# Banded attention and two expert mixtures on one core: output transposes behind the products with values, and one low part earlier

### What is the reference?

```python
scores = scale * q @ k.T + bias            # 2 x 8 heads, 768 tokens, head size 64
scores = where(keep, scores, -1e9)         # keep: one of the first 8 keys, or the last 96
a = softmax(scores)
x = (a @ v)                                # -> 1536 x 512
# first mixture, 8 experts, F = 1024
do_compute = x @ w_skip > 0
e = argmax(x @ w_gate)
x = x + where(do_compute, gate * (relu(x @ w1[e]) @ w2[e]), 0)
# second mixture, 4 experts, F = 1024
out = sum_e p[:, e] * (relu(x @ w1[e]) @ w2[e])
```

### Which lines change?

The output transposes are issued behind the product with values in each turn. Behind the loop the last transposes of probabilities come first, the last two products stand together before the logits, and one and two unread products are issued around the last output transposes. VectorE copies the last probabilities before the first low part of the expert weights, and normalises before the second. In the first step of the second mixture one of the two low parts of the output weights is made within the step.

```diff
--- before.py
+++ after.py
@@ -1355,11 +1355,11 @@
                         head_bias(2 + n)
                     if i == 4 and n == NB - 2:
                         token_rows()
-                unit_low(0, 0)
                 if not by_act(NU_ - 1):
                     probs_out(NU_ - 1)
+                unit_low(0, 0)
+                normalise(NB - 1, 1)
                 unit_low(0, 1)
-                normalise(NB - 1, 1)
                 add_logits(NB - 1)
                 dve.wait_ge(lg_add, NB)
             with dve.Else():
@@ -1711,7 +1711,7 @@
                                   xs_f[:, p, 1, 3:7, :].rearrange("p a c -> p (a c)"),
                                   xs[:, p, 0, 3:7, :, :].rearrange("p a k c -> p (a k c)").bitcast(F32), ALU.subtract).then_inc(s_lo, 1)

-            def step(m, half, b):
+            def step(m, half, b, begin=False):
                 def add(item, slot, f, copies):

                     dve.wait_ge(copied, by_step(m, half, b, 6, copies + f + 1))
@@ -1728,6 +1728,9 @@
                     add(2, 0, f, 0)
                 for f in range(2):
                     hidden(part[:, 0, f, :], f, 0, 1 + f)
+                if begin:
+
+                    w2_low(0, 0, 0, 1)
                 for f in range(2):
                     add(6, 0, f, 4)
                 for f in range(2):
@@ -1751,9 +1754,7 @@
                 for half in range(2):
                     begin = first and not half
                     if begin:
-                        step(m, half, 0)
-
-                        w2_low(0, 0, 0, 1)
+                        step(m, half, 0, True)
                         w2_low(0, 0, 1, 0)
                         outputs(m, half, 0, 0, True)
                         x2_low(3)
@@ -1916,20 +1917,22 @@
                         fill(*filled(u))
                     if u >= 1:
                         probs_T(u - 1)
-                    if n and i in (0, 3):
-                        outputs_T(n - 1, i // 3)
                     if n and i in (1, 4):
                         logits(n - 1, i // 3)
                     if u >= 2:
                         pv(u - 2)
+                    if n and i in (0, 3):
+                        outputs_T(n - 1, i // 3)
                     if u < 2:
                         unread((3, 7)[u])
+                probs_T(NU_ - 1)
                 outputs_T(NB - 1, 0)
-                probs_T(NU_ - 1)
                 pv(NU_ - 2)
+                pv(NU_ - 1)
                 logits(NB - 1, 0)
-                pv(NU_ - 1)
+                unread(1)
                 outputs_T(NB - 1, 1)
+                unread(2)
                 logits(NB - 1, 1)
             with pe.Else():
                 pe.wait_ge(ld_small, 48)
```

### What does the profiler show before the change?

The page is one execution under the profiler, slowest core; times in us unless marked ns, Lnnn a source line. Parts: engine busy times, 40 slices in busy tenths (PEclk is TensorE's granted clock), DMA queues, the critical chain, the costliest instruction groups (busy, mean ns, idle before and its releaser), DMA issues.

```text
span 752.9 us, 11214 instructions
## 1 busy us (share of the span) xinstructions
PE 732.4 (97%) x4155; PEld 647.2 (86%) x4156; DVE 462.2 (61%) x923; ACT 324.7 (43%) x585; POOL 86.8 (12%) x123
## 2 busy tenths in 40 slices
PE   7999998799999999999999999999999999999996
PEld 4988888487888979899898898998989989899895
DVE  6766765899989876633753752654474285265442
ACT  4665655488988634322341340522333134043130
POOL 4101000126336500000000000000000000000203
PEclk9999999799999999999999999999999999999999
DMA  9869951799977210200110030030011002000102
GB/s 156 181 163 277 250 170 37 267 388 381 336 252 107 71 57 1 80 33 1 57 56 2 1 113 0 1 111 0 0 56 56 0 6 106 0 0 0 56 28 84
DMA packets 85969, 74.11 MB, mean 98 GB/s; under 512 B 52642, under 2 KB 58788, under 8 KB 85924
## 3 DMA queue, kind: packets, MB, share of 16 engines
q1 hardware_dynamic: 81924, 64.97, 28.6%
q0 software_dynamic: 3456, 8.43, 4.4%
q10 hardware_dynamic: 544, 0.13, 0.1%
HBM read 67.19 MB, written 6.33 MB: 98 GB/s over the span
## 4 chain that ended last, share of the span: by engine, by line
PE 92%; DVE 4%; ACT 1%; issue 1%; DMA 1%; POOLq 0%; DVEq 0%; POOL 0%; SPq 0%
PE ps L2190 34%; PE ps L2156 31%; PE ps L2050 12%; PE ps L1859 3%; PE ps L1884 2%; PE ps L1883 2%; PE ps L1868 2%; PE ps L1833 1%; PE ps L1902 1%; PE ps L2025 1%; PE ps L1892 1%; DVE ql L1255 1%; DVE X L1298 1%; PE ps L2019 0%; ACT qh L931 0%
## 5 line engine op out<-in xcount | busy, mean ns | idle before, releaser
L2156 PE MATMUL ps<-xs,w1s 128*128 128x384 f32 x1344 | 237.1, 335 | 0.4 <-DVE xs_f L1702 0.4
L2156 PEld LDWEIGHTS ps<-xs,w1s 128*128 128x128 f32 x1344 | 233.5, 188 | 2.8 <-DVE xs_f L1702 0.7
L2190 PE MATMUL ps<-w2s,h_hi 128*128 128x512 f32 x760 | 234.6, 390 | 0.0
L2190 PEld LDWEIGHTS ps<-w2s,h_hi 128*128 128x128 f32 x760 | 142.2, 188 | 28.9
L2190 PE MATMUL ps<-w2s,h_lo 128*128 128x512 f32 x380 | 148.2, 390 | 0.0
L1748 DVE SCALAR_TENSOR_TENSOR X<-ps,prn,X 128x512 f32<-128x512 f32 x84 | 63.0, 750 | 121.8 <-PE ps L2190 121.3
L1119 ACT ACTIVATE shared<-ps 128x384 f32<-128x384 f32 x94 | 45.2, 488 | 183.6 <-PE ps L2156 183.6
L1719 DVE TENSOR_TENSOR shared<-ps,shared 128x384 f32<-128x384 f32 x96 | 52.4, 556 | 93.0 <-ACT shared L1119 69.8
L2190 PEld LDWEIGHTS ps<-w2s,h_lo 128*128 128x128 f32 x380 | 71.3, 188 | 14.9
L904 POOL DMA_INDIRECT out<-X,dst_i x12 | 11.6, 968 | 479.8 <-DVE X L1748 479.8
L1122 ACT ACTIVATE h_hi<-shared 128x384 fp32r<-128x384 f32 x96 | 49.8, 525 | 35.9 <-DVE shared L1719 35.9
(11 more groups left out here) (198 smaller groups left out, 837.0 us busy)
## 6 DMA issues: line engine op xcount, KB each, us to landing
ring<-in_moe_w SPq DMA_DIRECT2D x24, 1024.0 KB, 10.9
raw<-in_moe_w SPq DMA_DIRECT2D x16, 1024.0 KB, 5.2
shared<-in_moe_w SPq DMA_DIRECT2D x8, 1024.0 KB, 10.0
X<-in_v SPq DMA_DIRECT2D x16, 192.0 KB, 2.9
ys_d<-X SPq DMA_DIRECT2D x8, 384.0 KB, 3.2
X<-in_k SPq DMA_DIRECT2D x14, 192.0 KB, 4.2
shared<-in_q SPq DMA_DIRECT2D x14, 192.0 KB, 4.3
X<-in_v SPq DMA_DIRECT2D x16, 96.0 KB, 2.7
```

The source lines that it names most:

```text
L2156: mm = pe.matmul(out_, w1s[:, wp, WI[name], c, f * P:(f + 1) * P], xs[:, 3 * b:3 * b + 3, xp, XI[name], c, :], start=(not onto and x == 0 ...
L2190: mm = pe.matmul(ps[:, 6 + k % 2, :], h_, w2s[:, wp, c, :], start=(x == 0 and c == 0), stop=(x == 2 and c == 3))
```

### How fast was the old version?

| | |
|---|---|
| median of 3 runs | 754.96 us (754.7 to 755.13) |
| the profiled execution's own time | 754.7 us |
| its span | 752.9 us |
| TensorE matmuls busy | 732.4 us (97%) |
| VectorE busy | 462.2 us (61%) |
| ScalarE busy | 324.7 us (43%) |
| chain that ended last | TensorE 92%, VectorE 4% |
| attention's last logits added at | 132.0 us |
| mean granted clock of TensorE | 0.991; 0.50 from 132 to 142 us |

### What was expected?

TensorE was taken to bound the kernel nearly everywhere, so its idle time could be won: 1.3 + 0.9 + 0.9 = 3.1 us, plus 0.2 us for the clock. Forecast 751.7 us, range 750.0 to 753.5.

### Faster or slower?

The kernel needs nearly the same time, 0.39% less.

The changed kernel takes 752.42 us (median of 13 executions, 751.61 to 755.38), the kernel before 755.33 us (13 executions beside them). The ratio is 0.9961, with a 95% interval of 0.995 to 0.9973: 2.9 us faster.

A forecast was written before the change was run, and what follows sets the result against it.

The forecast's parts named there:

- The loop: Attention's loop: with the product with values issued first, output transposes find their data ready, six small waits go; 1.3 us won.
- The rival feared for it: Attention's loop: later transposes delay ScalarE's copy, logits wait 0.58 us at 14 places; about 760 us; slower by over 0.2%: 0.05.
- The end of attention: Behind attention's loop: probabilities first, logits last; the last normalise begins about 0.9 us sooner and logits fill its time; 0.9 us.
- The low part of the output weights: Second mixture's first step: one low part moved into VectorE's idle time, the second then in time, both TensorE waits go; 0.9 us.
- The fillers: Unread products in idle time at attention's end might hold the clock up a little longer in routing; 0.2 us.

### Why was the prediction right, with its terms mis-sized?

**Main cause.** The kernel became 2.9 us faster (755.33 to 752.42 us, ratio 0.9961, 0.995 to 0.9973) because TensorE, which works 97% of the span, waits less for VectorE at three places. Measured between the same instructions in the traces: attention's loop 109.21 to 107.28 us, the end of attention 6.73 to 5.70 us, the first outputs of the second mixture 4.17 to 3.05 us, together 4.1 us. The medians keep 2.9 us of it; in the traces the rest is lost in start, routing and first mixture, which the change doesn't touch.

**The loop, expected 1.3 us, measured 1.93 us.** The forecast was that the output transposes, issued behind the product with values, find the normalised outputs ready. They do: the six waits are gone, and between 14 and 128 us the trace of the changed kernel lists no wait of TensorE. The size was taken from the idle time of the matmul rows, which is short: at one such wait the row shows 0.21 us, while the distance from the matmuls before to those behind grows from 0.44 to 0.81 us. The loop's new order alone gave 754.38 us against 755.99 us. The rival feared for it, 0.58 us lost at each of 14 places because the copy of the outputs comes later, didn't appear: in nine traces with the new order the loop takes 107.24 to 107.29 us, in five without it 109.19 to 109.25 us.

**The end of attention, expected 0.9 us, measured 1.03 us.** The forecast was that with the probabilities' transposes first and the logits last the last normalise begins 0.9 us sooner and the logits fill its time. It begins at 127.32 instead of 128.88 us; 0.53 us of that come from the stages ahead, 1.03 us from the end. The six logit products start at 127.12 us and run under it. VectorE's copy of the last probabilities, now ahead of a low part of 1.2 us, begins at 125.26 instead of 126.50 us. Which of these moves brings how much wasn't run apart, but for the fillers. What the part brings in the whole was counted too simply. That part alone made the kernel slower, 757.15 against 755.99 us and 758.05 against 755.56 us, although its stage was shorter in both traces. What its two traces differ in is the granted clock: behind attention TensorE runs at 1.2 GHz for 10.24 us in one and for 17.07 us in the other. Where this stretch reaches into the first mixture, that takes 122.30 instead of 119.21 us. The changed kernel itself shows both: in two traces of it the first mixture took 119.23 and 122.08 us, the spans 750.7 and 753.8 us. Why ten of the first twelve executions of the part alone took 756.2 us or more isn't shown; nine of them have a mean granted clock of 0.984 to 0.988, as the trace with 17.07 us has, but one, at 757.8 us, has 0.992. With the loop's order and the low part beside it, the same part did no harm: 2.9 and 3.2 us faster with it, 2.3 us without.

**The low part of the output weights, expected 0.9 us, measured 1.12 us.** The forecast was that with one of the two low parts made earlier both waits go. Both are gone, and the idle time was short as in the loop. With this part alone the kernel took 754.56 us against 755.99 us. The loop and this part together gave 753.3 us against 755.56 us.

**The fillers, expected to gain 0.2 us.** The forecast was that the unread products around the last output transposes hold the clock up a little longer in routing. This step failed: without them the kernel takes the same, 752.46 us, and the end 5.69 instead of 5.70 us. The clock fell at 130.9 us with them and at 131.1 us without. Nine more of them in routing's wait did hold the clock up there, and the kernel took 754.65 us; in its trace the low stretch came later and lay over the first mixture's first products.

**What was missing from the sum.** The forecast was 3.3 us of gain, 3.1 us of waits and 0.2 us of clock, and the medians show 2.9 us. That they are so close is luck, since two errors cancel: the three stages gave 4.1 us instead of 3.1 us, and the clock, counted as a gain of 0.2 us, took time back. In the two profiled executions the balance is: 4.1 us won (1.93, 1.03 and 1.12), 1.40 us lost at the start, where TensorE fell to 1.2 GHz from about 8 to 15 us, 0.42 us lost in routing, where it waits 0.4 us for the first gather; 4.1 - 1.4 - 0.4 = 2.3 us, and the spans differ by 2.2 us. The start code is the same in both kernels. All six traces with the loop's new order and no unread products added at the start have the low clock at the start (17.44 to 17.65 us), but so have two of the four with the old order, in which it rose only at 13.5 and 13.9 us (16.77 and 16.95 us). So the low clock there isn't bound to the change; whether the change makes it more frequent isn't shown. Nor is it shown what makes the gather wait 0 to 1.0 us.

The Trainium skill, page "TensorE: Matmul & The Clock Gate", section "What's actually happening", says that the gate's window runs freely and isn't tied to the kernel's start, and that the place where the clock changes varies with it. The traces agree on the place: in two traces of the changed kernel it first rose at 4.6 and 5.2 us and fell behind attention at 130.9 and 131.5 us. That the low stretch there was 10.24 us long in one and 17.07 us in the other is what these traces show beside it.

### What carries over to other kernels?

Take the price of a wait on TensorE from start to start of the matmuls around it, at a place with the wait and at one without; the idle time of the row gave two thirds to three quarters of it here (1.3 of 1.93 us, 0.85 of 1.12 us). An order that lets the next product run while another engine finishes is worth that price at every turn that had the wait (6 of 14 here), as long as the moved work isn't needed before the next turn. Where single changes are worth 1 us and the clock's low stretch can move by more, compare stages in the traces as well as medians: the stage shows what the edit does, the medians what is kept.

### What did the runs show of the hardware?

Filling an idle gap with unread products isn't safe by itself. Nine products in a gap of 2.7 us kept the clock at 2.4 GHz through it, but the stretch at 1.2 GHz came 6.9 us later (137.8 instead of 130.9 us). In the gap and the routing behind it, it had cost nothing: routing took 11.18 us with the fillers and 11.07 us without. Later it lay over the first mixture's first products, which took 2.6 us more in that trace. The medians point the same way (with the fillers 754.65 us, the kernel before beside it 755.56 us; without them 752.42 and 755.33 us), with intervals that overlap narrowly. The same holds at the start: three products brought the start to 16.05 us in four of four traces, and the medians didn't follow (753.18 beside 753.06 us).
